# Attention ahead of two expert layers: row maxima and subtraction on VectorE, turned x copied by ScalarE, x loaded in two pieces

## What was changed

The row maxima are taken straight from the turned scores in PSUM, and VectorE also subtracts them, writing the difference to SBUF; ScalarE's copy of those scores and GpSimd's subtraction go. In a steady step ScalarE makes all four copies of turned x, in the order 2, 3, 0, 1, and TensorE turns the pairs in that order. Turning pairs 0 and 1 now waits for the subtraction. The small expert-choice scratch and the ranks change place to bank 5, so that the choice waits for the copy of p2, and TensorE's order of ranks, turned slots and read-outs changes. x of a batch comes in two transfers instead of eight (four instead of eight for the first), and the zeros for the heads are issued behind x of batch 2, in three transfers instead of nine.

```diff
+        def turned_half(half):
+            return bank(half).rearrange("p (r n) -> p r n", n=NS)
-        RANKS = PAIRS * 2 * NS
+        RANKS = NB // 2
         def ranks(n):
-            return bank(4)[:, RANKS:RANKS + n * E + n]
+            return bank(5)[:, RANKS:RANKS + n * E + n]
         def load_x(engine, b, par, half):
-            for h in range(half * HALF, (half + 1) * HALF):
-                engine.dma_start(xin[par][:, h, :, :]..., x[b, h]...).then_inc(xin_loaded[par][half], 16)
+            own = slice(half * HALF, (half + 1) * HALF)
+            engine.dma_start(xin[par][:, own, :, :]..., x[b, own]...).then_inc(xin_loaded[par][half], 16)
 # SyncE
             expert_unit(0, 0)
-            sp.wait_ge(zero_set, 1)
-            for e in range(E):
-                sp.dma_start(data_of(slot_x[e * REGION:e * REGION + P, :]), in_halves(zero[:, :])).then_inc(heads_zeroed, 16)
-            sp.dma_start(data_of(slot_x[P:2 * P, :]), in_halves(zero[:, :])).then_inc(heads_zeroed, 16)
             for b in range(2, B):
                 load_x_next(b, b % 2)
+                if b == 2:
+                    sp.wait_ge(zero_set, 1)
+                    expert_unit(0, 1)
+                    for r in range(2):
+                        at = slice(r * GW + G, (r + 1) * GW - G)
+                        sp.dma_start(slot_x.rearrange("(e s) n -> s e n", s=REGION)[0:P, :, at],
+                                     zero[:, 0:GW - 2 * G].unsqueeze(1).to_broadcast([P, E, GW - 2 * G])).then_inc(heads_zeroed, 16)
+                    sp.dma_start(data_of(slot_x[P:2 * P, :]), in_halves(zero[:, :])).then_inc(heads_zeroed, 16)
                 if b == 3: ...
-                if b == 2:
-                    expert_unit(0, 1)
 # GpSimd
-            def shift(b, par):
-                for half in range(2):
-                    v, own = rows_half(par, half)
-                    pool.wait_ge(rowmax_done, 2 * b + half + 1)
-                    pool.tensor_tensor(v, v, rowmax[par][:, own]..., ALU.subtract).then_inc(shifted, 1)
             def step(b, par, scattering=True):
-                shift(b, par)
 # ScalarE
-            def copy_rows(s, par):
-                for half in range(2):
-                    act.wait_ge(scores_turned, 2 * s + half + 1)
-                    nc.scalar.copy(prob[par][:, 2 * half:2 * half + 2, :], bank(half)...).then_inc(rows_divided, 1)
             def softmax(s, par, reuse=None):
                 copy_scores(s, par)
                 copy_pT(s - 1)
-                copy_rows(s, par)
             def step(s, par, reuse=None):
-                copy_x(0, PAIRS * s + 1)
+                for k, j in enumerate((2, 3, 0, 1)):
+                    copy_x(j, PAIRS * s + k + 1)
                 copy_p2(s - 1)
-                copy_x(2, PAIRS * s + 3)
                 split_first(s)
                 softmax(s, par, reuse)
 # VectorE
             def row_maxima(s, par):
                 for half in range(2):
-                    dve.wait_ge(rows_divided, 2 * s + half + 1)
-                    v, own = rows_half(par, half)
-                    nc.vector.tensor_reduce(rowmax[par][:, own], v, AX.X, ALU.max).then_inc(rowmax_done, 1)
+                    dve.wait_ge(scores_turned, 2 * s + half + 1)
+                    _, own = rows_half(par, half)
+                    nc.vector.tensor_reduce(rowmax[par][:, own], turned_half(half), AX.X, ALU.max).then_inc(rowmax_done, 1)
+            def shift_rows(s, par):
+                for half in range(2):
+                    dve.wait_ge(rowmax_done, 2 * s + half + 1)
+                    v, own = rows_half(par, half)
+                    nc.vector.tensor_tensor(v, turned_half(half), rowmax[par][:, own]..., ALU.subtract).then_inc(shifted, 1)
             def front(s, par, reuse=None):
-                choose(r, par, bank(7), between=lambda: copy_x(3, PAIRS * s + 4))
+                dve.wait_ge(p2_copied, b + 1)
+                choose(r, par, bank(5))
                 divide_slots(b)
                 column_maxima(s, par)
+                copy_turned_slots(b)
                 dve.wait_ge(batch_ranked, r + 1)
                 find(r, par, CH, ROUTE * r + 6, ranks(CH))
                 row_maxima(s, par)
-                copy_turned_slots(b)
+                shift_rows(s, par)
                 read_out(b, other, 1, reuse)
             def back(s, par):
                 sum_rows(s, par, 0)
-                copy_x(1, PAIRS * (s + 1) + 2)
                 sum_rows(s, par, 1)
 # TensorE
             def step(s, par):
-                pe.wait_ge(xin_loaded[par][0], 16 * HALF * in_turn)
-                pe.wait_ge(rows_divided, 2 * s)
+                pe.wait_ge(xin_loaded[par][1], 16 * in_turn)
+                pe.wait_ge(xread_copied[0], 2 * r + 1)
+                for j in range(2, PAIRS):
+                    transpose_x(j, par)
+                pe.wait_ge(xin_loaded[par][0], 16 * in_turn)
+                pe.wait_ge(shifted, 2 * s)
                 for j in range(2):
                     transpose_x(j, par)
                 pe.wait_ge(xread_copied[1], 2 * r + 1)
                 ...
                 turn_p2(other)
-                pe.wait_ge(xin_loaded[par][1], 16 * HALF * in_turn)
-                pe.wait_ge(xread_copied[0], 2 * r + 1)
-                for j in range(2, PAIRS):
-                    transpose_x(j, par)
                 pe.wait_ge(p2_copied, b + 1)
                 ...
                 score(s)
                 pe.wait_ge(xread_copied[1], 2 * r + 2)
+                turn_p(b, other)
                 pe.wait_ge(tally_done, r + 2)
-                turn_p(b, other)
-                pe.wait_ge(s_divided, b + 1)
                 ...
                 rank_rows(ranks(CH), par, CH, par).then_inc(batch_ranked, 1)
+                turn_slots(b)
                 turn_scores(s, par)
                 pe.wait_ge(pT_copied, b + 1)
                 read_rows(b, 0)
+                read_rows(b, 1)
                 pe.wait_ge(slots_found, r + 1)
-                turn_slots(b)
-                read_rows(b, 1)
                 pe.wait_ge(sread_copied, b + 1)
                 read_rows(b, 2)
```

More of the change, by code:

```diff
@@ L206, in build @@
         scores_turned = sem("scores_turned")
-        rows_divided = sem("rows_divided")
         rowmax_done = sem("rowmax_done")
@@ L420, in load_first_x @@
         def load_first_x(engine, half):
-            for h in range(half * HALF, (half + 1) * HALF):
-                engine.dma_start(xin[0][:, h, :, :].rearrange("p c d -> p (c d)"), x[0, h].rearrange("(p c) d -> p (c d)", c=CH)
-                                 ).then_inc(first_pair_loaded[h // 2], 16)
+            for j in range(half * HALF // 2, (half + 1) * HALF // 2):
+                own = slice(2 * j, 2 * j + 2)
+                engine.dma_start(xin[0][:, own, :, :].rearrange("p h c d -> p h (c d)"),
+                                 x[0, own].rearrange("h (p c) d -> p h (c d)", c=CH)).then_inc(first_pair_loaded[j], 16)
         def store_slots(engine, a, half):
@@ L431, in load_x @@
         def load_x(engine, b, par, half):
[L432 to L435, removed]
+            own = slice(half * HALF, (half + 1) * HALF)
+            engine.dma_start(xin[par][:, own, :, :].rearrange("p h c d -> p h (c d)"),
+                             x[b, own].rearrange("h (p c) d -> p h (c d)", c=CH)).then_inc(xin_loaded[par][half], 16)
         @block.sync
@@ L584, in split_unit @@
                 pool.tensor_tensor(lo, stage[:, q % 2, :], hi.bitcast(F32), ALU.subtract).then_inc(weights_split, 1)
-            def shift(b, par):
-                for half in range(2):
-                    v, own = rows_half(par, half)
-                    pool.wait_ge(rowmax_done, 2 * b + half + 1)
-                    pool.tensor_tensor(v, v, rowmax[par][:, own].unsqueeze(2).to_broadcast([P, CH * H // 2, NS]),
-                                       ALU.subtract).then_inc(shifted, 1)
             def divide(b, par):
@@ L603, in scatter @@
                 if not last and chunks[0] == 0:
-                    pool.wait_ge(heads_zeroed, 16 * (E + 1))
+                    pool.wait_ge(heads_zeroed, 48)
                     for k in range(2):
@@ L641, in _ @@
                 split_first(b)
-            shift(B - 1, 1)
             divide(B - 1, 1)
@@ L760, in copy_x @@
                 act.wait_ge(xT_made, made)
-                nc.scalar.copy(xT[:, j, :], bank(j)).then_inc(xT_copied[0], 1)
+                nc.scalar.copy(xT[:, j, :], bank(j)).then_inc(xT_copied[j % 2], 1)
             def copy_p2(b):
@@ L772, in copy_scores @@
                                    ).then_inc(score_copied, 1)
-            def copy_rows(s, par):
-                for half in range(2):
-                    act.wait_ge(scores_turned, 2 * s + half + 1)
-                    nc.scalar.copy(prob[par][:, 2 * half:2 * half + 2, :], bank(half).rearrange("p (c n) -> p c n", n=HN)
-                                   ).then_inc(rows_divided, 1)
             def copy_pT(b):
```

(35 more changed lines are left out.)

## The computation

```python
B, H, S, Ns, D = (8, 8, 512, 32, 64)
def _attn_ref(x, state):
    scale = 1.0 / np.sqrt(D)
    scores = scale * np.matmul(x, state.transpose(0, 1, 3, 2))
    scores = scores - scores.max(-1, keepdims=True)
    a = np.exp(scores)
    a /= a.sum(-1, keepdims=True) + 1e-09
    xread = np.matmul(a, state)
    scores2 = scale * np.matmul(state, x.transpose(0, 1, 3, 2))
    scores2 = scores2 - scores2.max(-1, keepdims=True)
    a2 = np.exp(scores2)
    a2 /= a2.sum(-1, keepdims=True) + 1e-09
    sread = np.matmul(a2, x)
    return np.concatenate([xread, sread], axis=2)
# rows (4608 x 512): each goes to its best expert of 8 (512 -> 1024 relu -> 512),
# weighted by two gates; then 512 -> 2048, a piecewise quadratic gate, -> 512
```

## The kernel as it stood

| | before |
|---|---|
| median of three runs | 1301.64 us |
| profiled execution, its own time | 1303.34 us |
| its span | 1301.5 us |
| granted TensorE clock, mean | 0.993 |
| TensorE (PE) busy | 1269.0 us, 98% |
| VectorE (DVE) busy | 951.7 us, 73% |
| ScalarE (ACT) busy | 419.0 us, 32% |
| GpSimd (POOL) busy | 387.1 us, 30% |
| PE busy in 80 to 100 us / in 140 to 200 us | 17.37 of 20 us / 60.00 of 60 us |
| DVE, ACT, POOL busy in 80 to 100 us | 17.03, 14.82, 16.97 of 20 us |
| copy of turned x, 128x512: DVE L1156 / ACT L761 | 688 ns / 593 ns |
| subtraction of 128x512 on POOL, L590 | 1047 ns |
| DVE tensor by tensor of 128x512 with a PSUM operand, L1533 | 667 ns |

### One profiled run, no edit

How to read it: one execution, slowest core, us unless ns; L and a number is a source line. 1 busy time by engine, 2 the same in 40 slices (tenths; PEclk the granted TensorE clock), 3 DMA queues, 4 the chain that set the end, 5 groups by cost and what they waited for, 6 DMA issues and landing times.

```text
span 1301.5 us, 21266 instructions
## 1 busy us (share of the span) xinstructions
PE 1269.0 (98%) x6857; PEld 1042.8 (80%) x6858; DVE 951.7 (73%) x2041; ACT 419.0 (32%) x678; POOL 387.1 (30%) x241
## 2 busy tenths in 40 slices
PE   7788999999999999999999999999999999999998
PEld 4666888888888888888888888788888888888887
DVE  5677898989898989957677576675775766757444
ACT  5666223333333322422322222222222222222232
POOL 2678474687653569350100100100001001000010
PEclk9899999999999999999999999999999999999999
DMA  8875474676673648320100000100100001000000
GB/s 195 263 231 178 148 199 118 159 186 150 168 168 100 172 137 242 107 106 17 41 25 17 33 17 17 42 17 17 41 17 35 17 17 42 17 11 30 1 33 17
DMA packets 81758, 115.41 MB, mean 89 GB/s; under 512 B 16528, under 2 KB 46992, under 8 KB 81168
## 3 DMA queue, kind: packets, MB, share of 16 engines
q1 hardware_dynamic: 41616, 64.96, 18.0%
q10 hardware_dynamic: 33600, 30.42, 9.2%
q0 software_dynamic: 6464, 18.98, 4.0%
HBM read 69.80 MB, written 44.14 MB: 88 GB/s over the span
## 4 chain that ended last, share of the span: by engine, by line
PE 90%; DVE 1%; issue 0%; ACT 0%
PE area L1971 29%; PE area L1985 28%; PE area L1920 16%; PE area L1875 16%; PE area L1827 0%; PE area L1932 0%; PE area L1957 0%; DVE first_xs L1267 0%; PE area L1683 0%; DVE area L1261 0%; DVE orow L1552 0%; DVE rows L1098 0%; DVE area L1125 0%; ACT first_xs L846 0%; DVE match L1062 0%
## 5 line engine op out<-in xcount | busy, mean ns | idle before, releaser
L1971 PE MATMUL area<-ys,W 128*128 128x512 f32 (+1 forms) x1728 | 394.8, 377 | 1.0 <-issue 1.0
L1985 PE MATMUL area<-W,gs 128*128 128x512 f32 x1632 | 393.5, 389 | 0.0
L1971 PEld LDWEIGHTS area<-ys,W 128*128 128x128 f32 x1728 | 313.1, 188 | 62.9 <-issue 2.0
L1985 PEld LDWEIGHTS area<-W,gs 128*128 128x128 f32 x1632 | 305.4, 188 | 62.9 <-DVE gs L1537 0.2
L1438 DVE STREAM_TRANSPOSE area<-hrow 32x256 f32<-32x256 f32 x576 | 262.6, 456 | 37.9 <-ACT hrow L871 29.3
L946 ACT ACTIVATE gate<-gate,half_col 128x512 f32<-128x512 f32 (+1 forms) x144 | 100.8, 700 | 378.1 <-DVE gate L1527 376.4
L1527 DVE TENSOR_SCALAR gate<-area 128x512 f32<-128x512 f32 (+1 forms) x144 | 95.3, 662 | 160.8 <-PE area L1971 160.7
L1920 PE MATMUL area<-W,hs 128*128 x888 | 210.1, 392 | 0.0
L731 POOL DMA_INDIRECT out<-orow,out_row x32 | 30.8, 963 | 594.1 <-ACT orow L962 505.6
L1875 PE MATMUL area<-W,xs 128*128 x864 | 201.9, 389 | 0.0
L1920 PEld LDWEIGHTS area<-W,hs 128*128 128x128 f32 x888 | 165.0, 188 | 40.6 <-issue 6.9
(11 more groups left out here) (226 smaller groups left out, 728.1 us busy)
## 6 DMA issues: line engine op xcount, KB each, us to landing
stage<-in_moe_w SPq DMA_DIRECT2D x64, 256.0 KB, 4.6
stage<-in_moe_w SPq DMA_DIRECT2D x16, 1024.0 KB, 8.3
sorted_y<-ytile ACTq DMA_DIRECT2D x38, 256.0 KB
tile_y<-ytile ACTq DMA_DIRECT2D x38, 256.0 KB
xtile<-slot_x ACTq DMA_DIRECT2D x144, 64.0 KB
yrow<-sorted_y SPq DMA_DIRECT2D x32, 256.0 KB, 2.6
xin<-in_x SPq DMA_DIRECT2D x60, 128.0 KB, 3.5
stage<-in_moe_w_in SPq DMA_DIRECT2D x4, 1024.0 KB, 5.1
```

The source lines that it names most:

```text
L1971: last = nc.tensor.matmul(HIDDEN[n % 2][:, 0:width], wq[:, wp, :], ys[par][:, yp, k, 0:width], start=(k == 0 and wp == HI and yp == HI), s ...
L1985: last = nc.tensor.matmul(SUMS[a], gs[n % 2][:, gp, a * P:(a + 1) * P], W[:, q // 2 + 2, wp, at:at + DM], start=(n == 0 and gp == HI and w ...
```

## Expected

TensorE, busy almost throughout from about 130 us, was taken to bound the kernel, so only the attention stage before that counts. 7.3 us less 4.9 less some 0.4 is 2 us gained: 1299.6 us, range 1294.5 to 1304.

## On the chip

Run time stayed within half a per cent, up by 0.24%.

The changed kernel took 1304.91 us (median of nine, 1301.08 to 1309.05) beside 1301.49 us for the kernel before: ratio 1.0024, interval 1.0013 to 1.0035. It is slower by a quarter of a per cent; a gain of 0.15% was forecast.

The account below looks back on a forecast made before the run.

Parts of the forecast that it names:

- the old steps: Attention stage before the change: five steady steps taken as 64.4 us, so five new ones of 13.85 us give back 4.9.
- The gain at the start: Second score of the attention stage: about 7.3 us come off, as x of the third batch stops queueing behind the zeros.
- The longer chain in each step: Steady attention steps: pairs 2 and 3 turned only after the read-out of chunk 0, 7.75 us after the score; 13.85 us each.
- the tail: A loss of some 0.4 us at the tail, subtracted in the sum; the prediction does not say more.
- The strongest way to the other side: Attention steps: the longer chain is 14.6 us a step and the wait for expert weights stays, 1305 us; slower given 0.18.

Follow-up runs that it names:

- the second chip: Chip of the last two follow-up runs; the changed kernel, unaltered, took 1302.71 us there, ratio 1.0010 to the kernel before.

## Afterwards

### Why the prediction was wrong

The forecast was 1299.6 us, range 1294.5 to 1304; measured were 1304.91 us beside 1301.49 for the kernel before, ratio 1.0024. The main cause of the loss is the new order in which the pairs of x are turned. With that order alone put back, and all else as changed, the kernel took 1299.07 us beside 1302.75 for the kernel before, ratio 0.9971 where the changed kernel had 1.0024, and 1.0010 on the second chip. Its shortest step took 11.93 us from score to score, against 13.35 as changed and 12.32 in a steady step before; its five steps took 67.4 us against 68.1, because one of 15.73 is among them, with a wait of 3.12 us for x and transposes at the lower clock. The forecast had the length of the new steps nearly right; what failed is the length of the old steps, against which it set them.

- **The gain at the start: right in kind, too large.** It was said that 7.3 us would come off the score that waits for x of the third batch (batch 2), since x no longer queues behind the zeros. It came 5.0 us earlier (38.94 against 43.98). TensorE still waited 2.0 us for that x, and turned it at the lower clock (granted 0.54 from 31.5 to 35.1 us), sixteen transposes in 3.53 us instead of 1.94:

```profile
31.56 3.53 PE L1641 MATMUL area<-ident,xin 128*128 128x128 f32 x16 [1.98 <-DMA xin<-in_x]
```

  The transfers alone, on the kernel before, gave a ratio of 0.9978: they do gain.

- **The longer chain in each step: right, and somewhat shorter than said.** The forecast had pairs 2 and 3 wait for maxima, subtraction, exponential and read-out until 7.75 us after the score, and the copy of p2 exposed: 13.85 us a step. The trace has 7.57 us, 1.10 us of wait for the copy, and 13.35 us; with x landing late one step took 14.16 and one 13.87. Five steps are 68.1 us, where 69.25 were forecast.

- **The old steps: the term that was mis-sized, and the step that failed.** The forecast set its five new steps against "the former 64.4 us"; in the trace of before, five steps are 64.7 (43.98 to 108.64). That sum has a step of 14.73 us, in which TensorE waited 2.1 us for a score copy and then ran at the lower clock. In these two stretches of before the third number from the end is the granted clock, here below 1.00:

```profile
73.00:75.00 2.00, 1.51 (x7) 1.52 (x8) 1.50 (x3) 1.71 (x3) 0.56 (x1) 0.61 0.94 328
75.00:77.00 2.00, 2.00 (x14) 1.24 (x12) 1.61 (x5) 1.73 (x5) 0.93 (x1) 0.54 0.90 258
```

  The other four took 12.10 to 12.93 us. Five of 12.32 us, the steady step that the forecast itself read, are 61.6. Against those the new ones lose 6.5 us, more than the start gains. With the 0.4 us that the forecast gave to the tail this makes the kernel 1.9 us slower, an estimate; measured were 3.4 us, and 1.6 on the second chip. How often the step of 14.73 us comes is not known; there is one trace of the kernel before.

- **The baseline was one execution.** Traced executions compared, the changed kernel is 2.26 us faster (1301.08 against 1303.34), near the 2 us of the forecast. That is luck: half of it (1.1 us) arose behind the attention stage, which is the only one that was changed. Medians compared, it is 3.4 us slower. The difference of 5.7 us is how far the two traced executions lay from their medians, 1.85 above and 3.8 below. The 1303.34 us stood beside a median of 1301.64 when the forecast was made.

- **The clock was left out.** The forecast put no loss of clock into its new steps. Of nine executions of the changed kernel, the one at a mean granted clock of 0.997 took 1301.08 us and the one at 0.991 took 1309.05. With eight matmuls of ones in the wait of each step, and nothing else changed, the kernel took 1300.13 us beside 1302.71 for the changed kernel on one chip, at a mean clock of 0.9970 against 0.9956. How a fall costs was seen in the kernel that loads the halves of x in the other order: sixteen transposes 3.49 us instead of 1.94, a step 14.98 instead of 13.35. That these falls make the long executions of the changed kernel itself fits the numbers, but no trace caught one. Nor do they alone make it slower than before: on the chip where it took 1302.71 us, the changed kernel and the one before both had a mean clock of 0.9956, and the changed one took 1.4 us more in the mean. The clock does not put the kernels in order either: with the old order of the pairs put back the mean clock was the lowest of all the runs, 0.9928, and the median the shortest, 1299.07 us.

- **The strongest way to the other side** was given as a chain of 14.6 us a step with the wait for expert weights kept, 1305 us. That the time came out near it is luck: the step was 13.35 us, and the 2.1 us wait of TensorE was gone.

- **Late x is a part, of a size not shown.** In the trace of the changed kernel x that landed late made two of the five steps longer, by 0.8 and 0.5 us. With the half of x that is needed first also freed and loaded first, the kernel took 1302.45 us beside 1302.75, ratio 0.9994, interval 0.9982 to 1.0006, which overlaps the 0.9997 to 1.0024 of the changed kernel on the second chip. The forecast had no term for it.

### What to carry to other kernels

Before a trace's step times go into a sum, compare that execution's own time with the median, and take the price of a step from its undisturbed instances. When work is moved between engines, redraw the order of one step with its banks: here a transpose that filled the wait for a copy was worth more than one that came ahead of it, and the move of the maxima and the subtraction cost nothing that was measured (1299.07 us with it and the old order of pairs, 1299.59 with the new transfers alone), while the reordering beside it lost. A wait taken away at the start of a pipeline is kept only as far as the next limit allows: of 10.4 us gained at batch 2 by the transfers alone, 3.1 were left at batch 7.

### What the runs showed of the hardware

In the trace of the kernel with the halves of x swapped, all five steady steps have the same wait of 2.31 to 2.34 us for the read-out; in three of them the transposes behind it ran at a granted clock of 1.00 and took 1.94 us, in two it fell to 0.5 and they took 3.49 and 3.46. In the changed kernel on the second chip even a wait of 3.06 us left them at 1.97. So the length of the wait alone does not tell whether the clock falls. The Trainium skill, TensorE: Matmul & The Clock Gate, Part 1 (the HAM clock gate), says that the array's clock has just two levels, 1.2 and 2.4 GHz, and that lack of activity brings the lower one. The granted clock of 0.50 and 1.00 in these stretches agrees with the two levels.

Matmuls that compute nothing, 1.9 us of them in each of six steps, went with a median 2.6 us lower on one chip, although they shortened no undisturbed step in the trace.
